# Four PSUM places for the first keys and queries, dense layers from slot 26, and reciprocals spread by one transposition

### What is the reference?

```python
scores = q @ k.T / 8                      # 4 batches, 8 heads, 576 positions, head size 64
kth    = the 32nd largest score of each row
attn   = softmax(where(scores >= kth, scores, -1e9)); x = attn @ v   # x: 2304 x 512
x      = ((x @ w_a) * (x @ w_b)) @ w_out  # 512 -> 1536 -> 512
e      = argmax(x @ w_gate)               # one of 8 experts for each token
out    = softmax(x @ w_gate)[e] * (relu(x @ w1[e]) @ w2[e])          # 512 -> 1024 -> 512
```

### What does the change do?

The first four turns (three of keys, one of queries) each get a PSUM place of their own, the three banks of the dense layers and half of another; ScalarE makes their high halves and VectorE subtracts their low halves straight from PSUM. The loads for them are issued by SyncE for one head and by ScalarE for the other, and the queries' zero columns are made by ScalarE. `A_FROM` goes from 28 to 26, and the splitting of the dense weights begins one slot earlier. `qk_full`, which keeps the turned values for GpSimd's subtraction, has one buffer where it had two. For tiles of two heads GpSimd widens the reciprocals to 128 columns, and one transposition spreads them; tiles of mixed heads keep their two matmuls.

```diff
-A_FROM, B_FROM = 28, 9
+A_FROM, B_FROM = 26, 9
...
-    FIRST_SPLIT = 2
+    FIRST_SPLIT = 1
...
-        qk_full = sb1("qk_full", [P, 2, WIDEST])
+        qk_full = sb1("qk_full", [P, WIDEST])
...
+        wide_rec = sb1("wide_rec", [P, 2, P])
...
+        FIRST_PLACE = [mB[:, i, :] for i in range(3)] + [tB[:, 512:1024]]
...
+        def load_first_heads(eng, a):
+
+            for x, xh, semaphore, chunks in ((kraw, kh, k_in, MAIN), (qraw, qh, q_in[0], 2)):
+                form = "(p i) d -> p i d" if chunks == MAIN else "(i p) d -> p i d"
+                rows = xh[a][0:chunks * P, :]
+                rows = rows.rearrange(form, i=MAIN) if chunks == MAIN else rows.rearrange(form, p=P)
+                eng.dma_start(x[:, 0:chunks, a * D:(a + 1) * D], rows).then_inc(semaphore, 16)
+                if chunks == MAIN:
+                    eng.dma_start(x[0:REST, MAIN, a * D:(a + 1) * D], xh[a][MAIN * P:S, :]).then_inc(semaphore, 16)
...
-            load_k(0, 0)
-            load_q(0, 0)
+            load_first_heads(sp, 0)
...
-            pool.wait_ge(dve_init, INITS)
-            for what in FIRST_TURNS:
-                lower_qk(what)
...
+            def widen(got):
+
+                if not last_of(got):
+                    return
+                hf, m, _ = got
+                turn, slot = turn_no(hf, m), turn_slot(m)
+                pool.wait_ge(rec_ready, turn)
+                if turn > 2:
+                    pool.wait_ge(rec_spread, turn - 2)
+                heads = 1 if TILE[m] == MIXED else 2
+                pool.tensor_copy(wide_rec[:, turn % 2, 0:heads * D].rearrange("p (a d) -> p a d", a=heads),
+                                 rec[:, slot, 0:heads].unsqueeze(2).broadcast_to([P, heads, D])).then_inc(rec_wide, 1)
...
                         lower_qk(what)
+                    widen(stage(g, s, LAG_V))
                     scale_x(spread_at(g, s))
...
-            dve.memset(q_both[:, :, ZERO].bitcast(F32), 0.0).then_inc(dve_init, 1)
...
+            for n, what in enumerate(FIRST_TURNS):
+                dve.wait_ge(qk_copied, copied_through(what))
+                for rows, src, hi, lo in low_parts(what):
+                    dve.tensor_tensor(lo, FIRST_PLACE[n][rows, src], hi.bitcast(F32), ALU.subtract).then_inc(qk_low, 1)
...
-                if n >= 2:
-                    act.wait_ge(qk_low, LOW_BY[n - 1])
-                act.copy(qk_full[:, n % 2, 0:width(what)], src[:, 0:width(what)]).then_inc(qk_whole, 1)
+                act.wait_ge(qk_low, LOW_BY[n])
+                act.copy(qk_full[:, 0:width(what)], src[:, 0:width(what)]).then_inc(qk_whole, 1)
...
-            act.wait_ge(dve_init, INITS)
-            for what in FIRST_TURNS:
-                copy_qk(what)
+            load_first_heads(act, 1)
+            act.wait_ge(ident_set, 1)
+            for j in range(2):
+                act.mul(q_both[:, j, ZERO], ident[:, 0:REST], 0.0).then_inc(zero_set, 1)
+            for n, what in enumerate(FIRST_TURNS):
+                act.wait_ge(qk_turned, n + 1)
+                for rows, cols, hi in high_parts(what):
+                    act.copy(hi, FIRST_PLACE[n][rows, cols]).then_inc(qk_copied, 1)
...
-            for what in FIRST_TURNS:
-                turn_qk(what)
+            for n, what in enumerate(FIRST_TURNS):
+                if what[0] == "q":
+                    pe.wait_ge(q_in[0], 32)
+                    raw, chunks = qraw, (0, 1)
+                else:
+                    pe.wait_ge(k_in, 64)
+                    raw, chunks = kraw, ((0, 1), (2, 3), (MAIN,))[what[3]]
+                for u, i in enumerate(chunks):
+                    ins = pe.transpose(FIRST_PLACE[n][:, u * P:(u + 1) * P], raw[:, i, :], ident[:, :])
+                ins.then_inc(qk_turned, 1)
+            pe.wait_ge(zero_set, 2)
...
-                        pe.wait_ge(rec_ready, turn)
-                        for a in range(2):
-                            cols = slice(a * REST, (a + 1) * REST) if mixed else slice(0, P)
-                            of = rec[:, slot, 0 if mixed else a:1 if mixed else a + 1]
-                            ins = pe.matmul(oB[a * D:(a + 1) * D, at:at + (REST if mixed else P)],
-                                            of.broadcast_to([P, D]), ident[:, cols], start=True, stop=True)
+                        if mixed:
+                            pe.wait_ge(rec_ready, turn)
+                            for a in range(2):
+                                ins = pe.matmul(oB[a * D:(a + 1) * D, at:at + REST], rec[:, slot, 0:1].broadcast_to([P, D]),
+                                                ident[:, a * REST:(a + 1) * REST], start=True, stop=True)
+                        else:
+
+                            pe.wait_ge(rec_wide, turn)
+                            ins = pe.transpose(oB[:, at:at + P], wide_rec[:, turn % 2, :], ident[:, :])
                         ins.then_inc(rec_spread, 1)
```

More of the change, by code:

```diff
@@ L273, in program @@
         ident_steps, ident_set, pool_set = sem("ident_steps"), sem("ident_set"), sem("pool_set")
-        dve_init = sem("dve_init")
+        dve_init, zero_set = sem("dve_init"), sem("zero_set")
         qk_turned, qk_whole, qk_copied, qk_low = sem("qk_turned"), sem("qk_whole"), sem("qk_copied"), sem("qk_low")
@@ L283, in program @@
         rec_steps, rec_ready, rec_spread = sem("rec_steps"), sem("rec_ready"), sem("rec_spread")
+        rec_wide = sem("rec_wide")
         x_copied = sem("x_copied")
@@ L477, in program @@
         X_SLOT = (BEGIN[PAIRS] + LAG_X, LAG_X - 1)
-        INITS = 7
+        INITS = 6
+        def load_first_heads(eng, a):
[6 more added lines that the diff above has]
+                    eng.dma_start(x[0:REST, MAIN, a * D:(a + 1) * D], xh[a][MAIN * P:S, :]).then_inc(semaphore, 16)
         block = ctx.enter_context(nc.Block())
@@ L631, in lower_qk @@
                     pool.drain()
-                    pool.tensor_tensor(lo, qk_full[rows, nth(what) % 2, src], hi.bitcast(F32), ALU.subtract
+                    pool.tensor_tensor(lo, qk_full[rows, src], hi.bitcast(F32), ALU.subtract
                                        ).then_inc(qk_low, 1)
                 pool.drain()
-            pool.wait_ge(dve_init, INITS)
-            for what in FIRST_TURNS:
-                lower_qk(what)
             def mask(got):
```

### What does the profiler show before the change?

How to read it: one execution, slowest core, us unless ns; L and a number is a source line. 1 busy time by engine, 2 the same in 40 slices (tenths; PEclk the granted TensorE clock), 3 DMA queues, 4 the chain that set the end, 5 groups by cost and what they waited for, 6 DMA issues and landing times.

```text
span 1275.5 us, 24038 instructions
## 1 busy us (share of the span) xinstructions
PE 1184.0 (93%) x8324; PEld 1050.6 (82%) x8324; DVE 903.5 (71%) x1990; ACT 747.0 (59%) x1581; POOL 667.4 (52%) x642
## 2 busy tenths in 40 slices
PE   3665699999999999999999999999979999998998
PEld 2554599999799899889999979989767888887886
DVE  4999999999999998988999989600552543334400
ACT  4877887776778767677776767622113433433342
POOL 4765765444556554455544534422115776676833
PEclk9877899999999999999999999999969999999999
DMA  4232211510331221131141032042245145554100
GB/s 125 76 77 62 74 24 27 133 32 16 83 90 33 73 74 38 40 98 44 34 119 32 21 84 62 5 142 108 70 157 182 39 155 178 176 177 160 39 10 12
DMA packets 151283, 101.44 MB, mean 80 GB/s; under 512 B 81597, under 2 KB 130749, under 8 KB 151168
## 3 DMA queue, kind: packets, MB, share of 16 engines
q1 hardware_dynamic: 144544, 83.93, 22.7%
q0 software_dynamic: 4000, 11.28, 2.5%
q10 hardware_dynamic: 2624, 4.72, 1.0%
HBM read 90.46 MB, written 11.27 MB: 80 GB/s over the span
## 4 chain that ended last, share of the span: by engine, by line
PE 83%; DVE 2%; issue 1%; POOL 1%; ACT 1%; DVEq 0%; POOLq 0%; SPq 0%
PE mB L1248 24%; PE mB L1261 15%; PE sB L1469 7%; PE mB L1469 6%; PE tB L1357 6%; PE oB L1325 6%; PE sB L1300 5%; PE mB L1474 3%; PE sB L1474 3%; PE tB L1509 2%; PE oB L1341 1%; PE mB L1271 1%; PE tB L1211 1%; DVE e_lo L862 1%; PE oB L1461 1%
## 5 line engine op out<-in xcount | busy, mean ns | idle before, releaser
L816 DVE MAX8 top<-work 128x8 f32<-128x576 f32 x432 | 304.1, 745 | 0.0
L646 POOL TENSOR_TENSOR score<-score,under 128x576 f32<-128x576 f32 x144 | 185.3, 1287 | 169.9 <-ACT under L1086 169.4
L1248 PE MATMUL mB<-x_hi,w_hi 128*128 128x256 f32 (+1 forms) x768 | 234.3, 305 | 0.0
L1248 PE MATMUL mB<-x_hi,w_lo 128*128 128x256 f32 (+1 forms) x768 | 227.2, 296 | 0.0
L1248 PE MATMUL mB<-x_lo,w_hi 128*128 128x256 f32 (+1 forms) x768 | 227.1, 296 | 0.0
L828 DVE MATCH_REPLACE8 work<-top,work 128x576 f32<-128x576 f32 x288 | 211.7, 742 | 0.0
L1261 PE MATMUL mB<-hT,wo 128*128 128x256 f32 (+1 forms) x768 | 195.1, 406 | 0.0
L1261 PEld LDWEIGHTS mB<-hT,wo 128*128 128x128 f32 x768 | 142.0, 190 | 35.3 <-issue 0.2
L861 DVE CAST e_hi<-e_raw 128x4096 fp32r<-128x4096 f32 x16 | 48.4, 3024 | 161.1 <-SPq L615 115.2
L1248 PEld LDWEIGHTS mB<-x_lo,w_hi 128*128 128x128 f32 x768 | 145.9, 190 | 0.0
L1248 PEld LDWEIGHTS mB<-x_hi,w_hi 128*128 128x128 f32 x768 | 145.7, 190 | 0.0
(11 more groups left out here) (168 smaller groups left out, 2405.5 us busy)
## 6 DMA issues: line engine op xcount, KB each, us to landing
e_raw<-in_moe_w_dram SPq DMA_DIRECT2D x16, 2048.0 KB, 11.8
wo<-in_moe_w_out_dram SPq DMA_DIRECT2D x32, 768.0 KB, 4.7
vsb<-in_v_dram SPq DMA_DIRECT2D x64, 128.0 KB, 2.6
kraw<-in_k_dram SPq DMA_DIRECT2D x32, 128.0 KB, 2.5
qraw<-in_q_dram SPq DMA_DIRECT2D x64, 64.0 KB, 2.1
rows_dram<-yrow ACTq DMA_DIRECT2D x15, 256.0 KB, 2.1
hT<-in_moe_w_a_dram SPq DMA_DIRECT2D x12, 256.0 KB, 3.0
hT<-in_moe_w_b_dram SPq DMA_DIRECT2D x12, 256.0 KB, 2.7
```

What stands on the lines that cost most here:

```text
L646: pool.tensor_tensor(score[:, m % RING, 0:S], score[:, m % RING, 0:S], under[:, :], ALU.subtract).then_inc(masked, 1)
L816: ins = dve.max(best8, src)
L1248: ins = pe.matmul(bank[:, 0:size], ww[:, w, kk, at], x[:, kk, 0:size], start=n == 0, stop=n == 3 * KD - 1)
```

### How long did it take before?

| what | value |
|---|---|
| time, median of 3 (range) | 1276.28 us (1275.12 to 1276.91) |
| profiled execution: its time, its span | 1277.32 us, 1275.5 us |
| TensorE busy | 1184.0 us, 93% |
| VectorE busy | 903.5 us, 71% |
| ScalarE busy | 747.0 us, 59% |
| GpSimd busy | 667.4 us, 52% |
| chain that ended last | TensorE 83%, VectorE 2% |
| load of one block of `w_out` (768 KB), issue to landing, median | 4.7 us |

### What did the forecast say?

VectorE's search was taken to bind from about 20 to 150 us, TensorE from 150 us on. Minus 6, minus 10, minus 5 with 2 back, plus 10 were summed to about minus 11: 1265 us, range 1254 to 1274.

### Faster or slower?

Change in run time: +1.5%.

The kernel after takes 1295.15 us (median of 4, 1293.86 to 1298.79) against 1276.6 us before in the same series: 1.0149 times the time before, 95% interval 1.0125 to 1.0174. It is slower by 18.5 us; 1265 us were forecast, and a slower kernel was given a chance of 0.05. The profiled execution after took 1295.1 us with a span of 1293.2 us.

What follows compares the result with a forecast made beforehand.

Steps and rivals of the forecast that it cites:

- The wait for weights: Slot 22, third output block: weights issued behind the query load stall TensorE some 3.5 us in three batches; plus 10 us.
- Starting the dense layers two slots earlier: Dense layers from slot 26: about 3 us of dense work moves from last batch to first; minus 5 us.
- 2 us given back: Slots 26 to 44 become lighter than VectorE's search, about 5.2 us a slot; 2 of the 5 us come back.
- Reciprocals: One transposition replaces matmuls: 0.2 us for each of some 52 full turns in TensorE's stretch; minus 10 us.
- The earlier start: Kernel start, first transposes to first scores: four PSUM places and loads on two queues; minus 6 us, kept whole.
- The losing case: Weights later still and light slots waiting for VectorE: 6 us more in each of three batches, 1281 us.

### Why was the prediction wrong?

The main cause of the slower time is that a block of output weights arrives late. With the dense layers laid from slot 26, the second chunk's third output block begins in slot 22; its weights stand in SyncE's queue behind the query load that slot 22 itself releases, and they land some 4 us after TensorE has run out of work, in three batches. With two such loads moved ahead in the queue, and nothing else changed, the kernel took 1272.81 us in place of 1295.15: 22.3 us. With the old plan put back and the rest of the change kept it took 1265.79 us; the new plan alone in the old kernel took 1303.9.

- **The wait for weights: right mechanism, too small a price. This is the step that failed.** The forecast named the block, slot 22 and the query load, and put a stall of 3.5 us in three batches, 10 us in all, where 22.3 us were measured. The waits in slot 22 were 4.20, 3.93 and 4.05 us, with 2.7 us more in slot 5 for the first chunk's third block (0.99 and 1.70), which the forecast left out: 14.9 us. Most of the rest is TensorE's clock, which the forecast put at nothing. Behind the three long waits the granted clock was 0.50 for 5.5 us, 0.52 for 5.8 us and 0.54 for 3.7 us, that is 1.2 GHz for nearly all of these stretches, and then 1.00 again; at half speed some 2.8, 2.8 and 1.7 us of work were lost, 7 us in all. Behind the two waits in slot 5 it stayed at 1.00. The Trainium skill, in "TensorE: Matmul & The Clock Gate", section "HAM oscillation — how this bites in real kernels", describes that a wait for a transfer can send the array back to its low clock; the trace agrees, with 0.52 behind a wait of 3.93 us.
- **Two other readings of that price agree.** From the start of slot 22's scores to that of slot 24's the kernel took 6.99, 6.73 and 5.89 us longer than with early weights, 19.6 us for 12.2 us of standing. And over the stretch that holds these waits, from 165 to 800 us (to 779.13 us, the same place, with early weights), TensorE was busy 611.28 us with late weights and 605.25 with early ones, 6.0 us more for the same work; another 3.2 us of difference in its busy time (9.2 over the whole run) lie before and behind that stretch, away from the waits.
- **Starting the dense layers two slots earlier: wrong sign.** It was booked as 5 us won, with 2 us given back. Compared without late weights, starting at 26 costs 7.0 us against 28 (1272.81 and 1265.79). The loss comes back in every batch: at the scores of slot 9 of the second, third and fourth batch the kernel from 26 is 1.45, 4.56 and 6.40 us behind, at the last slot's scores 10.2 us; behind them 2.9 us come back, as was meant by moving dense work away from the end. In the third batch slots 9 to 25 lose 5.85 us by the denser packing, and slots 26 to 44 return 4.02, at 5.35 us a slot. The forecast held that these light slots are limited by VectorE's search at 5.2 us a slot. That pace was right (slots 12 to 24 of the first batch took the search 62.5 us), but the limit was another: VectorE was busy 96.14 of 101.58 us there, TensorE 99.29, and of TensorE's 2.29 idle us 2.1 were waits for ScalarE's copies out of PSUM. Waits for these two copies, `b_sb` and `logit` of the dense layers, sum to 8.3 us between 130 and 900 us in the kernel from 26 with early weights; the kernels from 28 have none. Behind two of them the clock fell as well (0.58 from 176.4 to 180.0 us, 0.61 from 384.2 to 388.6). That they and the uneven packing make up the whole 7 us is read from the traces; no run isolated it, and why ScalarE's copies come late stays open.
- **Reciprocals: right sign, 7.3 us in place of 10.** The kernel from slot 28 with the old matmuls took 1273.11 us, with the transposition 1265.79. But 2.1 of the 7.3 us are luck: in the kernel with the old matmuls a VectorE operation of the first batch took 2.28 us behind a GpSimd subtraction (2.29 in the kernel before), and 0.15 us with the transposition, where the engines met at another phase. The other 5.2 us are 0.10 us for each of the 54 full turns from 157 us on, where 0.2 was taken for 52.
- **The earlier start: right sign, 4.2 us in place of 6.** The first scores did come 5.72 us earlier and the search kept the lead until 39 us. Then it lost 1 us twice, because a tiny VectorE operation met a GpSimd operation (last section).
- **The sum.** The forecast's own terms, 6, 10 and 5 won, 2 given back and 10 lost, add up to 9 won and not 11. Measured were 4.2 and 7.3 won, 7.0 and 22.3 lost: 17.8 us slower. That these add up to the whole change is so by construction, since each is the difference of two neighbouring kernels; it is no test of them (the 18.5 us above have another series' time before). The losing case that the forecast named, weights later still and light slots that wait for VectorE, 6 us more in each of three batches, came near in size: the three stops cost 6 to 7 us each. It was priced at 1281 us, where 18 us on top of 1265 make 1283, and it had the wrong reason: behind the wait TensorE was the busy engine, 5.72 of 5.80 us, at half its clock.

### What carries over to other kernels?

When a plan moves work earlier, look up for each transfer it needs which entry of the issuing queue stands before it, and what that entry waits for; a load whose own condition was met long ago is late if the queue's head is not (here the first block was done at about 535 us, and the load that needed its buffer was issued at 541.44). Price a standing TensorE by the wait and by the slow stretch behind it (here 12.2 us of standing and some 7 us of slow clock). Work that leaves a stretch is won only as far as the other engines can follow (here TensorE had 6.3 us less to do in the light slots, and they became 4.0 us shorter), so look at both stretches before the balance is moved.

### What did the runs show of the hardware?

A VectorE operation on 128x2 elements, 0.17 us in the median of its 64 times, took 1.27 us when it began just behind a GpSimd subtraction with operands in SBUF. The kernel after, first GpSimd, then VectorE:

```profile
39.09 1.27 POOL L729 TENSOR_TENSOR w_lo<-hT,w_hi 128x512 fp32r<-128x512 f32 x1
```

```profile
39.12 1.27 DVE L824 TENSOR_SCALAR rec<-den 128x2 f32<-128x2 f32 x1
```

It ends with the other (40.39 and 40.36 us), and it happened again at 50.46 us (1.17 us). The same two operations took 0.21 and 0.28 us in the kernel before, where the engines met at another phase; that is how some 2 us of the earlier start were lost. It is not special to this change: 22 of the 64 took over 0.3 us in the kernel before, 23 in the kernel after, and not the same ones. It shows as busy time, not as a wait. The Trainium skill, "SBUF — State Buffer", section "Who interferes with whom", says that such an operation (`tensor_scalar`) can need the SBUF ports that the two engines share, and that the later one then stands until the first ends; the trace agrees, with the two numbers above.
